# Sliding-window attention with sinks before two feed-forward layers: queries in halves of 64, probabilities scaled ahead of the transposes

### What does this kernel compute?

```python
def _attn_ref(q, k, v, n_sink, window):        # n_sink 4, window 128
    scores = scale * np.matmul(q, k.transpose(0, 1, 3, 2))
    rel = pos[:, None] - pos[None, :]
    keep = (pos[None, :] < n_sink) | ((rel >= 0) & (rel < window))
    scores = np.where(keep, scores, -1000000000.0)
    a = np.exp(scores - np.max(scores, axis=-1, keepdims=True))
    a = a / (np.sum(a, axis=-1, keepdims=True) + 1e-09)
    return np.matmul(a, v)
# x = attention output, heads side by side: [1536, 512]
def _moe_ref(x, w_in, w_out):
    h = x @ w_in
    return (h * np.clip(h + 3.0, 0.0, 6.0) / 6.0) @ w_out
def _moe2_ref(x, w_in, w_out):
    h = x @ w_in
    return (h * (1.0 / (1.0 + np.exp(-1.702 * h)))) @ w_out
```

### What does the change do?

- A row of scores is 64 + 128 + 4 = 196 columns instead of 260: the 128 queries of a block are taken as two halves of 64, and each half meets only its own 192 keys and the sinks. Four tiles (2 heads x 2 halves) of 64 contraction rows x 64 queries are issued after each other, each with 196 columns moving. The first 128 columns of a row are one whole block of keys (the lower half's block is the one before, the upper half's its own), the last 68 are half a block and the sinks.
- The transposes are one of 128 columns and one of 68 columns per head and step; the sinks come along in the second. The separate transposes of sinks and reciprocals, their copies ("sides") and GpSimd's spreading (`widen`) go.
- GpSimd multiplies the probabilities by the reciprocal sums, 4 tiles of 128 x 196 a group, before the transposes, which wait for it. The transposes run two groups behind the scores instead of one, the values product three instead of two; the ring of probabilities has 12 places instead of 6.
- The values product of a group takes 7 matmuls per head, 6 of them with 64 columns moving and one with 128, instead of 6 with 128 each.
- The normalising multiplication on VectorE becomes a plain copy to `x_all` on ScalarE. VectorE builds the masks at the start, from two bands that GpSimd makes.
- The values are loaded a second time in halves of 64 keys with the sinks (68 partitions). The keys' copy has more columns.

```diff
-                for h in range(2):
-                    pe.matmul(scores_at(k, h, 0, WIDTH[i]), queries(b, h, i), keys(b, h, i), start=True, stop=True
+                for h in range(2):
+                    if i:
+                        pe.matmul(half_scores_at(k, h, 0, 0, WIDTH), queries(b, h, i, 0), low_keys(b, h, i), start=True, stop=True)
+                    else:
+                        own = raw[b][h * DH:(h + 1) * DH, 0:SINKS + P]
+                        pe.matmul(half_scores_at(k, h, 0, 0, P), queries(b, h, i, 0), own[:, SINKS:SINKS + P], start=True, stop=True)
+                        pe.matmul(half_scores_at(k, h, 0, P, WIDTH), queries(b, h, i, 0), own[:, 0:TAIL], start=True, stop=True)
+                    pe.matmul(half_scores_at(k, h, 1, 0, WIDTH), queries(b, h, i, 1), high_keys(b, h, i), start=True, stop=True
                               ).then_inc(scores_ready, 1)
...
             def transposes(it, k):
-                if due(groups(it, k)):
-                    pe.wait_ge(T_copied[k % 2], groups(it, k))
+                if due(g):
+                    pe.wait_ge(T_copied[k % 2], g)
+                pe.wait_ge(scaled, 4 * g + 2 * (k % 2) + 2)
                 for h in range(2):
-                    pe.wait_ge(exps_ready, 2 * steps(it, k) + h + 1)
-                    for j, (_, _, column) in enumerate(WHOLE[BLOCK(k)]):
-                        last = pe.transpose(transposed_at(k, 2 * P)[:, h, j * P:(j + 1) * P],
-                                            probs[:, ring(k), column:column + P, h], identity[:, :])
+                    at = transposed_at(k)[:, 2 * h * P:2 * (h + 1) * P]
+                    pe.transpose(at[:, 0:P], probs_at(k, h)[:, 0:P], identity[:, :])
+                    last = pe.transpose(at[0:TAIL, P:2 * P], probs_at(k, h)[:, P:WIDTH], identity[:, :])
                 last.then_inc(transposed, 1)
...
-            def side_transposes(it, k):
...
+                if i:
+                    for h in range(2):
+                        pe.matmul(out_at(k, h, 0, 1), values[b][:, i - 1, heads[h]], whole_T(k, h, 0), start=True, stop=False)
+                tail(0, 2 * i, start=i == 0)
+                for h in range(2):
+                    pe.matmul(out_at(k, h, 1, 3), values[b][:, i, heads[h]], whole_T_of_both(k, h), start=True, stop=False)
+                tail(1, max(2 * i - 1, 1), stop=False)
+                tail(2, 2 * i + 2)
+                for h in range(2):
+                    pe.matmul(out_at(k, h, 3, 4), values[b][:, i + 1, heads[h]], whole_T(k + 1, h, 1), start=True, stop=False)
+                last = tail(3, 2 * i + 1)
+                last.then_inc(out_ready, 1)
...
-            def widen(it, k):
-                pool.tensor_copy(inverse[:, group_slot(k), :, :].rearrange("p k (h d) -> p (k h) d", h=2),
-                                 denominator[:, group_slot(k), :, :].rearrange("p k h -> p (k h)").unsqueeze(2)
-                                 .to_broadcast([P, 4, DH])).then_inc(widened, 1)
+            def scale(it, k):
+                pool.wait_ge(inverted, groups(it, k) + 1)
+                for j in range(2):
+                    for h in range(2):
+                        pool.tensor_scalar(probs_at(k + j, h), probs_at(k + j, h), denominator[:, group_slot(k), j, h:h + 1], None,
+                                           op0=ALU.mult).then_inc(scaled, 1)
...
-            def normalise(it, k):      # VectorE
-                dve.tensor_tensor(flat[:, bass.ds(at, 2 * P)], both_outs(), sides[:, group_slot(k), P:3 * P], ALU.mult
-                                  ).then_inc(x_copied, 1)
+            def outs_to_x(it, k):      # ScalarE
+                act.activation(flat[:, at:at + 2 * P], outs_at(k), ACT.Copy).then_inc(x_copied, 1)
...
-    T_LAG, D_LAG, S_LAG, V_LAG, X_LAG = 2, 2, 4, 4, 6
+    D_LAG, T_LAG, V_LAG, X_LAG = 2, 4, 6, 6
...
-            looped(pe, [two_steps(0, scores), once_a_group(S_LAG, side_transposes), two_steps(T_LAG, transposes),
-                        two_steps(V_LAG, values_product)])
+            looped(pe, [two_steps(0, scores), two_steps(T_LAG, transposes), once_a_group(V_LAG, values_product)])
```

More of the change, by code:

```diff
@@ L84, in score_runs, with half_plan, local_sink_attention_and_two_ffns @@
     return runs
-def paired_plan(n_blocks, sinks):
-    segs, starts, columns, at = [], [], [], {}
+def half_plan(n_blocks, sinks):
+    width = P + P // 2 + sinks
+    columns, key_at, tail_at = list(range(sinks)), [], []
     for block in range(n_blocks):
[L91 to L113, removed]
+        key_at.append(len(columns))
+        columns += list(range(block * P, (block + 1) * P))
+        if block + 1 < n_blocks:
+            columns += list(range(sinks))
+    for block in range(n_blocks):
+        tail_at.append(len(columns))
+        before = max(block - 1, 0) * P
+        row = list(range(block * P, (block + 1) * P)) + list(range(before + P // 2, before + P)) + list(range(sinks))
+        columns += row[width // 2:]
+    return width, key_at, tail_at, columns
+def local_sink_attention_and_two_ffns(nc, qk, v, v_halves, w1, w2, out, n_sink, window):
     BATCH, HEAD_PAIRS, _, QK = qk.shape
@@ L207, in local_sink_attention_and_two_ffns @@
         values = [attn(f"values{b}", [P, NB, P], F32) for b in range(2)]
-        sink_values = [attn(f"sink_values{b}", [P, 2, P], F32) for b in range(2)]
+        half_values = [attn(f"half_values{b}", [TAIL, 2 * NB, P], F32) for b in range(2)]
         zeros = attn("zeros", [P, BANK], F32R)
-        masks = attn("masks", [P, len(MASK_AT), WMAX], F32)
+        masks = attn("masks", [P, MASKS, WIDTH], F32)
+        bands = attn("bands", [P, 2, P], F32)
         identity = place("identity", [P, P], F32, at_identity)
-        probs = attn("probs", [P, PROBS_RING, WMAX, 2], F32)
-        probs_T = attn("probs_T", [P, 4, 2, 2 * P], F32)
-        sides = attn("sides", [P, 2, 3 * P], F32)
+        probs = attn("probs", [P, PROBS_RING, 2, WIDTH], F32)
+        probs_T = attn("probs_T", [P, 4 * 4 * P + 2 * P], F32)
         neg_max = attn("neg_max", [P, PROBS_RING, 2], F32)
@@ new lines, in high_keys, with queries, scores_at @@
+        def high_keys(b, h, i):
+            apart = TAIL_AT[i] - KEY_AT[i]
+            return raw[b][h * DH:(h + 1) * DH, KEY_AT[i]:KEY_AT[i] + 2 * apart].rearrange("p (s c) -> p s c", s=2)[:, :, 0:WIDTH // 2]
+        def queries(b, h, i, half):
+            at = KC + i * P + half * HALF
+            return raw[b][h * DH:(h + 1) * DH, at:at + HALF]
+        psum = ctx.enter_context(nc.psum_tensor("psum", [P, 8, BANK], F32))
+        def scores_at(k, h):
+            return psum[:, 2 * h + k % 2, 0:WIDTH]
@@ new lines, in half_scores_at, with probs_at, transposed_at, probs_T_at @@
+        def half_scores_at(k, h, half, lo, hi):
+            return psum[half * HALF:(half + 1) * HALF, 2 * h + k % 2, lo:hi]
+        def probs_at(k, h):
+            return probs[:, ring(k), h, :]
+        def transposed_at(k):
+            return psum[:, 4 + k % 2, :]
+        def probs_T_at(k):
+            return probs_T[:, k % 4 * 4 * P:(k % 4 + 1) * 4 * P]
+        def whole_T(k, h, half):
+            at = (k % 4 * 4 + 2 * h) * P + half * HALF
+            return probs_T[:, at:at + HALF]
@@ new lines, in whole_T_of_both, with tail_T, out_at, outs_at @@
+        def whole_T_of_both(k, h):
+            at, apart = (k % 4 * 4 + 2 * h) * P + HALF, 4 * P - HALF
+            return probs_T[:, at:at + 2 * apart].rearrange("p (k c) -> p k c", k=2)[:, :, 0:HALF]
+        def tail_T(k, h, half):
+            at = (k % 4 * 4 + 2 * h + 1) * P + half * HALF
+            return probs_T[0:TAIL, at:at + HALF]
+        def out_at(k, h, lo, hi):
+            return psum[h * DH:(h + 1) * DH, 6 + group_slot(k), lo * HALF:hi * HALF]
+        def outs_at(k):
+            return psum[:, 6 + group_slot(k), 0:2 * P]
@@ L273, in local_sink_attention_and_two_ffns @@
         inverted = sem("inverted")
-        widened = sem("widened")
-        widen_begun = sem("widen_begun")
+        scaled = sem("scaled")
+        scale_begun = sem("scale_begun")
+        scores_begun = sem("scores_begun")
         transposed = sem("transposed")
         T_copied = [sem(f"T_copied{i}") for i in range(2)]
-        sides_ready = sem("sides_ready")
-        sides_copied = [sem(f"sides_copied{i}") for i in range(2)]
         out_ready = sem("out_ready")
@@ L418, in load_body @@
                                  .rearrange("p (n d) -> p n d", n=NB)).then_inc(v_loaded[b], 16)
-                    for j in range(2):
-                        sp.dma_start(sink_values[b][2 * SINKS * j:2 * SINKS * (j + 1), j, :],
-                                     v_sinks[b, bass.ds(it, 1), :, :].rearrange("a p n -> (a p) n")).then_inc(v_loaded[b], 16)
+                    sp.dma_start(half_values[b][:, :, :],
+                                 v_halves[b, bass.ds(it, 1), :, :].rearrange("a p n -> (a p) n")
```

(120 more changed lines are left out.)

168 lines of the change are left out of this document (61 added, 107 removed).

### Where does the old version spend its time?

How to read it: one execution, slowest core, us unless ns; L and a number is a source line. 1 busy time by engine, 2 the same in 40 slices (tenths; PEclk the granted TensorE clock), 3 DMA queues, 4 the chain that set the end, 5 groups by cost and what they waited for, 6 DMA issues and landing times.

```text
span 604.0 us, 11151 instructions
## 1 busy us (share of the span) xinstructions
PE 596.1 (99%) x4089; PEld 529.1 (88%) x4089; DVE 410.5 (68%) x813; ACT 273.4 (45%) x587; POOL 168.8 (28%) x180
## 2 busy tenths in 40 slices
PE   8999999999999999999999999999999999999997
PEld 6878779898898989999898989999898999989896
DVE  5778996779896464765556987899755457644543
ACT  6778774456454232532324745456423234322322
POOL 3245441879910000000000797894000000000000
PEclk9999999999999999999999999999999999999999
DMA  7633281587876354453634568778637445455501
GB/s 237 229 124 141 95 334 36 193 296 252 309 311 229 138 193 173 151 215 132 231 123 157 191 222 287 259 282 309 229 139 261 174 157 211 135 212 209 214 29 70
DMA packets 16568, 119.09 MB, mean 197 GB/s; under 512 B 1936, under 2 KB 2832, under 8 KB 10384
## 3 DMA queue, kind: packets, MB, share of 16 engines
q1 hardware_dynamic: 16096, 118.20, 54.2%
q10 hardware_dynamic: 432, 0.39, 0.2%
HBM read 86.08 MB, written 32.51 MB: 196 GB/s over the span
## 4 chain that ended last, share of the span: by engine, by line
PE 89%; DVE 5%; issue 3%; ACT 2%; POOL 1%; DVEq 0%; ACTq 0%
PE psum L1030 12%; PE psum L1032 12%; PE psum L1031 12%; PE psum L1073 7%; PE psum L1072 7%; PE psum L1074 7%; PE psum L1067 6%; PE psum L1068 6%; PE psum L1069 6%; PE psum L960 4%; PE psum L1000 3%; PE psum L971 3%; DVE gated L902 1%; PE psum L1005 1%; POOL up_split L542 1%
## 5 line engine op out<-in xcount | busy, mean ns | idle before, releaser
L1030 PE MATMUL psum<-x_split,up_split 128*128 128x256 f32 x672 | 190.9, 284 | 0.5 <-POOL up_split L542 0.4
L1032 PE MATMUL psum<-x_split,up_split 128*128 128x256 f32 x672 | 190.1, 283 | 0.0
L1031 PE MATMUL psum<-x_split,up_split 128*128 128x256 f32 x672 | 190.1, 283 | 0.0
L1030 PEld LDWEIGHTS psum<-x_split,up_split 128*128 128x128 f32 x672 | 128.8, 192 | 4.9 <-POOL up_split L542 2.8
L1031 PEld LDWEIGHTS psum<-x_split,up_split 128*128 128x128 f32 x672 | 128.8, 192 | 1.6
L1032 PEld LDWEIGHTS psum<-x_split,up_split 128*128 128x128 f32 x672 | 128.8, 192 | 0.0
L542 POOL TENSOR_TENSOR up_split<-up_raw,up_split 128x512 fp32r<-128x512 f32 (+1 forms) x32 | 38.6, 1225 | 190.3 <-ACT up_split L633 190.3
L884 DVE TENSOR_TENSOR hidden<-psum,hidden 128x512 f32<-128x512 f32 x48 | 33.0, 687 | 77.5 <-PE psum L1032 77.5
L695 ACT ACTIVATE gated<-hidden,one_half 128x512 f32<-128x512 f32 x48 | 32.5, 719 | 100.2 <-DVE hidden L895 100.2
L1067 PE MATMUL psum<-gated_split,down_split 128*128 128x512 f32 x192 | 75.0, 391 | 0.0
L1068 PE MATMUL psum<-gated_split,down_split 128*128 128x512 f32 x192 | 75.0, 391 | 0.0
(11 more groups left out here) (80 smaller groups left out, 902.9 us busy)
## 6 DMA issues: line engine op xcount, KB each, us to landing
up_split<-kept_up SPq DMA_DIRECT2D x32, 1792.0 KB, 7.4
kept_up<-up_split SPq DMA_DIRECT2D x16, 1792.0 KB, 6.6
up_raw<-w SPq DMA_DIRECT2D x16, 512.0 KB, 8.6
down_raw<-w SPq DMA_DIRECT2D x16, 512.0 KB, 9.4
raw<-qk SPq DMA_DIRECT2D x7, 900.0 KB, 4.6
values<-v_keys SPq DMA_DIRECT2D x8, 384.0 KB
out<-y_stage SPq DMA_DIRECT2D x12, 256.0 KB, 8.6
raw<-qk SPq DMA_DIRECT2D x2, 194.0 KB, 4.1
```

The costliest lines, as they stand in the source:

```text
L1030: pe.matmul(product_at(q), w_high, x_high, start=d == 0, stop=False)
L1031: pe.matmul(product_at(q), w_high, x_low, start=False, stop=False)
L1032: last = pe.matmul(product_at(q), w_low, x_high, start=False, stop=d == 1)
```

### How fast was the old version?

| what | value |
|---|---|
| median of 3 executions | 605.78 us |
| the profiled execution, its own time | 605.78 us |
| span of the profiled execution | 604.0 us |
| TensorE busy | 596.1 us (99%) |
| VectorE busy | 410.5 us (68%) |
| ScalarE busy | 273.4 us (45%) |
| GpSimd busy | 168.8 us (28%) |
| TensorE on the chain that ended last | 89% |
| granted TensorE clock, mean | 0.999 |

### What happened to the run time?

Run time went up by 4.4%.

The changed kernel took 632.38 us (median of 4 executions, 630.94 to 633.65) against 605.45 us before (median of 4 too): ratio 1.0442, 95% interval 1.0415 to 1.0468. It is 26.9 us slower, where 599.5 was forecast. The span of the profiled execution is 631.7 us, that execution's own time 633.65.

What follows compares the result with a forecast made beforehand. TensorE was taken to set the attention's pace: 0.55 us off each of 16 full groups makes 8.8, against 2.5 for longer fill, drain and waits. 605.8 - 8.8 + 2.5 = 599.5 us, range 592 to 608.

Steps and rivals of the forecast that it cites:

- score, side and value work: TensorE in the attention, a full group: scores 0.2 us off, side transposes 0.25, values 0.1, together 0.55.
- a longer start and for waits: Attention: longer fill and drain costs about 1.5 us, some waits on the other engines another 1.
- its own bound for the columns alone: TensorE's scores: if four tiles overlap as two do, fewer columns alone would give 0.4 us off a group.
- the 1.5: Attention's start and end: a longer fill and drain costs about 1.5 us.
- The reading of one group: TensorE in the attention: one full group takes 3.68 us, 0.81 of it transposes, which stay.
- the new 3.1: TensorE in the attention: us a group after the change, with ScalarE just below at about 3.
- the step that failed: GpSimd in the attention: four scalings at about 0.35 us plus a weight part make 3.0 us a group, just below TensorE.
- this rival: GpSimd's scaling ahead of every transpose: 0.8 us a tile, up to 4.8 a group, kernel 622; slower by over 0.2%: chance 0.19.

### Why was the prediction wrong?

**The outcome and its causes.** The change made the kernel 26.9 us slower because three things outside TensorE took more than the halves gave. The sum, each step a pair of kernels that differ in one edit: with the halves in place, nobody scaling, the values' halves loaded in two transfers and the weight sums behind the last scaling, the kernel took 596.2 us, 9.6 less than the 605.8 before. With GpSimd scaling by four `tensor_scalar` a group it took 618.3 (+22.1). With the weight sums back ahead of the last scalings 624.0 (+5.7). With the one load of 68 partitions 632.4 (+8.4). The main cause is the +22.1, and the clock has no part in it: TensorE's mean granted clock was 0.997 in both kernels. The sizes hold in this order only; with nobody scaling, the one load cost 10.6.

**TensorE.** The prediction argued that TensorE set the pace, and that score, side and value work would fall by 0.55 us in 16 of 24 groups: 8.8 us, less 2.5 for a longer start and for waits, so 6.3. That TensorE's work falls held, and the size was low: with nothing else in the way the kernel gained 9.6. A group took 2.91 us on average against 3.59 in the same stretch before, and even the shortest of each three groups fell (3.22 to 2.81 between starts of scores), where the prediction took nothing off 8 of the 24. The terms of one group: scores 0.25 where 0.2 was taken (its own bound for the columns alone, 0.4, is not 196 for 260 of 1.08 us, which is 0.27); side transposes 0.33 where 0.25 was taken, though its own rows said 0.33; values 0.39 where 0.1 was taken. The later start, 1.6 us at the eighth group, came as the 1.5 said. The reading of one group was loose: it was called full, and had six transposes instead of eight. ScalarE was put at about 3 us a group, below the new 3.1; it was busy for 2.75 us of each 2.91, so it would be the next to hold TensorE up.

**GpSimd's price: the step that failed.** The prediction took a scaled tile of 196 columns at 0.35 us, by analogy with a 256-column copy at 0.40, and got 3.0 us a group "just below" TensorE. It measured 0.755 us. Four tiles and a weight part of 0.7 to 1.5 us made 4.29 us a group. A copy is another operation: four copies in the same place took 1.22 us and brought the kernel from 624.0 to 604.6, and one two-input multiplication over the same 784 columns took 1.49 us and brought 618.3 to 601.0. So 17.3 of the 22.1 us were the price of that one form, and not GpSimd's place ahead of the transposes; the other 4.8 are what scaling on GpSimd costs in the cheap form. Whether the dear form pays by instruction or by column no run separates. The Trainium skill, GPSIMD Engine Reference, section Engine selection, says two-input operations are about twice as slow there as on VectorE and one-input ones about line rate. The copies agree with that: 0.31 us for 196 columns, beside 0.32 for VectorE's `tensor_scalar` of the same size. `tensor_scalar` on GpSimd with a scalar per partition does not: 3.9 ns a column against 1.9 for the two-input form with the reciprocals broadcast.

The prediction did name this rival, with 0.8 us a tile and 622 us. With the slow load cured and nothing else, the kernel took 624.0. That the two are so near is partly luck, for the rival had a group at up to 4.8 us and knew nothing of the waits in GpSimd's queue. But its mechanism and its price of a tile were right; the chance given to slower, 0.19, and the range's end at 608 were the error, for nothing in the trace bore out 0.35 rather than 0.8.

**The load: a step that was missing.** The prediction had no term for the second load of the values. It landed 15 to 17 us after issue and TensorE waited for it. Padded to 128 partitions, with 1.9 times the bytes, it landed in 6.1 us (median) and the kernel took 10.2 us less; split in 64 and 4 partitions, 8.4 less. The Trainium skill, DMA: Bandwidth & Descriptors, section Why a DMA increments its semaphore by 16 and not by 1, says a transfer runs on the largest number of engines, up to 16, that divides the slowest dimension of both its sides: by that rule 68 partitions go to 4 engines, 64 and 128 to 16. The traces agree in kind; which engines moved it no row here shows. The old kernel's value loads had 128 partitions, and its sink loads held 4 KB each.

**GpSimd's queue: also missing.** GpSimd works in order. Its sums for the third weight block wait for a transfer, and that transfer is issued behind the last loads of the values, which wait for TensorE's values product. Before, it was issued at 75.3 us, and GpSimd did not wait for any weights in the attention. In the changed kernel it was issued at 95.7 us and landed 14.0 us later, and GpSimd stood still for 4.3 us with two scalings behind it, so that TensorE stood still for 5.5. With the values' halves in two transfers the weights landed in 9.6 us and GpSimd's wait was 0.5. So most of this wait came with the slow load and is in its 8.4 us; that the load of 68 partitions, issued 0.8 us ahead of the weights, held them up is likely and was not tested by itself. What moving the sums then gave, 5.7 us, is mostly not a wait: the sums are 2.9 us of work that stood ahead of the last two scalings, and 0.5 us was the wait; the rest goes with the clock.

**The clock.** It fell at such gaps. In the changed kernel TensorE was idle from 107.3 to 112.8 us, and its granted clock was 0.50 (1.2 of 2.4 GHz) from 110 to 120 us, so it came to its last transposes 1.9 us after the last scaling was done. With the loads split and the sums moved the clock was granted 1.00 there, and this took 1.0 us. Between 40 and 50 us of the changed kernel, where TensorE was busy for 5.6 of 10 us, the mean was 0.76. No run separates the clock's share from the rest; between the kernels of 624.0 and 618.3 us it is some 1.5 us behind the last scaling, read from two timelines.

**VectorE.** It looked free: in the changed kernel it was busy for 34 of the 56 us from 50 on. But with all scaling moved there (and two loads) the kernel took 608.6 us, where 598 had been expected. The engine then had no pause, and beside GpSimd a tile rose from 0.32 to 0.81 us. Sharing the scaling between both was worse than leaving it on GpSimd, 612.0 against 601.0. The Trainium skill, SBUF — State Buffer, section Who interferes with whom, says `tensor_scalar` on VectorE can, in some modes, take both its port pairs, of which GpSimd needs one, and whoever comes second is blocked for the other's whole instruction. Two tiles that took 1.54 us beside a GpSimd instruction of 0.84 us fit that (0.84 and twice 0.32 are 1.48); that they ran in such a mode no row shows.

**What was left.** With the scaling as one two-input instruction a group, the load in two, the sums last and the first weights loaded later, the kernel took 599.5 us, ratio 0.9897 (0.9881 to 0.9914) to the kernel before. With the first weights loaded as before it took 601.0, and the 4.8 us from there to 596.2 are the scaling on GpSimd; how much of them is GpSimd slowing VectorE's splits (about 1.1 us for 256 columns between 60 and 78 us in the kernel of 601.0 us, against 0.42 where GpSimd rested) was not taken apart.

### What carries over to other kernels?

Price an operation that moves to another engine by that operation in that form; if no row of the trace has it, the range must hold both the cheap and the dear neighbour. When an idle engine gets work on the critical path, read its whole queue: every old piece of work and every old wait that cost nothing now stands ahead of new work, and a transfer that it waits for can be held up by a change elsewhere. And look at the partition count of every new transfer: 68 is a worse number than 64 plus 4, or than 128.

### What did the runs show of the hardware?

- GpSimd, float32, 128 partitions: `tensor_scalar` with a scalar per partition 0.755 us for 196 columns; copy of 196 columns 0.31 us (1.22 us for four); `tensor_tensor` with one operand broadcast 0.84 us for 392 columns and 1.49 us for 784.
- VectorE's `tensor_scalar` on 196 columns: 0.32 us alone, 0.81 us beside a working GpSimd.
- A 408 KB load of 68 partitions took 15 and 17 us from issue to landing (two of eight), and a 768 KB load of 128 partitions 6.1 us (median) in the same place. A 512 KB load of weights issued 0.8 us behind the former landed in 14.0 us, behind the same bytes as 64 and 4 partitions in 9.6.
- TensorE was idle from 107.3 to 112.8 us; its granted clock was 0.50 from 110 to 120 us, and one step of its transposes took 0.21 us instead of 0.11.
- Four tiles of 64 x 64 on TensorE, two heads and two halves of queries, overlap: a group's eight matmuls of 196 columns took 0.83 us, against 1.08 us for four of 260 columns that overlap in pairs.
